# Attention with two MLPs on one core: q stored head by head, first factors in PSUM, another order of the first tile, and new slot tables

## The edit

`q_w` is stored as (head, pair, step) where it was (pair, head, step), so one DMA row is X * C elements long and not C. In the first tile q is loaded ahead of k. ScalarE copies the first two sets of left factors of each lane (`a_t` at even places, and `trees` level 1) into PSUM, and VectorE's `q_first` multiplies by these copies; the copy for lane 0 stands ahead of `clear_pads`. `make_near_masks` stands behind lane 0's `q_first` instead of ahead of everything. The load of v, and the weights behind it, wait for group 3 of lane 0 and not of lane 1. ScalarE places lane 0's near scores one level earlier and makes `w_hi` 3 one step earlier. Lane 1's group 8 stands ahead of both outputs of lane 0. For tiles 2 to 5, groups 7 and 8 move one slot earlier (in tile 3 groups 5 and 6 too).

```diff
-E_SLOTS = {1: (3, 6, 9, 13, 16, 19, 21, 24), 2: (3, 5, 8, 12, 15, 18, 21, 24), 3: (3, 6, 10, 13, 16, 19, 21, 24),
-           4: (3, 5, 9, 12, 15, 18, 21, 24), 5: (3, 7, 9, 11, 13, 16, 21, 24)}
+E_SLOTS = {1: (3, 6, 9, 13, 16, 19, 21, 24), 2: (3, 5, 8, 12, 15, 18, 20, 23), 3: (3, 6, 10, 13, 15, 18, 20, 23),
+           4: (3, 5, 9, 12, 15, 18, 20, 23), 5: (3, 7, 9, 11, 13, 16, 20, 23)}
...
-BEFORE += [[("Y", 0, 0)], [("level", 1, LEVELS)], [("Y", 0, 1)], [("Y", 1, 0), ("Y", 1, 1), ("busy", 0, 0)]]
+BEFORE += [[("level", 1, LEVELS)], [("Y", 0, 0), ("Y", 0, 1)], [("Y", 1, 0), ("Y", 1, 1), ("busy", 0, 0)]]
...
-W_BEFORE = {2: [0], 3: [1], 4: [2], 5: [3]}
+W_BEFORE = {2: [0], 3: [1], 4: [2, 3]}
...
-        q_w = sb("q_w", [128, X, 2, C])
+        q_w_heads = sb("q_w", [128, 2, X, C])
+        q_w = q_w_heads[:, :, :, :].rearrange("p s x t -> p x s t")
...
+        def first_factors(lane, side):
+            return lane_left[lane][side][:, 0:XL * C // 2]
...
                 sp.dma_start(a_t[:, cols], alpha[0:128, cols]).then_inc(ld_a[lane], 16)
-                sp.dma_start(k_t[:, cols], k[0:128, cols]).then_inc(ld_k[lane], 16)
                 sp.wait_ge(zeroed, lane + 1)
                 for hh in range(2):
                     sp.dma_start(q_early[64 * hh:64 * hh + D, xs, hh, :],
                                  q[hh * D:hh * D + D, cols].rearrange("p (x t) -> p x t", x=XL)).then_inc(ld_q[lane], 16)
+                sp.dma_start(k_t[:, cols], k[0:128, cols]).then_inc(ld_k[lane], 16)
...
                 if f == 1:
-                    sp.wait_ge(scored[1], 3)
+                    sp.wait_ge(scored[0], 3)
                     load_v(0)
...
+            def copy_first_factors(lane):
+
+                act.wait_ge(ld_a[lane], 16)
+                act.activation(first_factors(lane, 0),
+                               tree_of(lane, 0).rearrange("p (n two) -> p n two", two=2)[:, :, 0],
+                               ACT.Copy).then_inc(left_copied[lane], 1)
+                act.wait_ge(tree_made[lane], 1)
+                act.activation(first_factors(lane, 1), tree_of(lane, 1), ACT.Copy).then_inc(left_copied[lane], 1)
...
+                    if what == "level" and l == 1 and lane == 1:
+                        copy_first_factors(lane)
                     if what == "level" and l < LEVELS - 1:
                         act.wait_ge(tree_made[lane], l)
-                        if l > 2:
-                            act.wait_ge(q_grown[lane], 2 * l)
+                        act.wait_ge(q_grown[lane], 2 * l)
                         copy_left_totals(lane, l + 1)
+                    if what == "level" and l == LEVELS - 2 and lane == 0:
+                        place_near_first(lane)
...
-                    if what == "level" and l == LEVELS - 1 and lane == 0:
-                        place_near_first(lane)
...
             act.sem_inc(stored, 16)
+            copy_first_factors(0)
             act.wait_ge(zeroed, 3)
             clear_pads()
...
-                    by = tree_of(lane, side)[rows].rearrange("p (x n) -> p x n", x=xs.stop - xs.start)
+                    by = (tree_of if lane is None else first_factors)(lane, side)[rows].rearrange(
+                        "p (x n) -> p x n", x=xs.stop - xs.start)
...
                     if l == 1:
-                        dve.wait_ge(ld_a[lane], 16)
                         dve.wait_ge(ld_q[lane], 32)
+                        dve.wait_ge(left_copied[lane], 1)
                         q_first(lane, q_early, 0)
-                        dve.wait_ge(tree_made[lane], 1)
+                        dve.wait_ge(left_copied[lane], 2)
                         q_first(lane, q_early, 1)
-                        dve.wait_ge(near_masks_made, 2)
+                        if lane == 0:
+                            make_near_masks()
+                            dve.wait_ge(near_masks_made, 2)
...
-            dve.wait_ge(zeroed, 3)
-            make_near_masks()
```

More of the change, by code:

```diff
@@ L208, in attention_mlp @@
         py = psum("py", [128, 512])
-        RAW2 = [q_w[:, :, :, :].rearrange("p x s t -> p (x s t)")[:, 2 * DM * i:2 * DM * (i + 1)] for i in range(5)]
+        RAW2 = [q_w_heads[:, :, :, :].rearrange("p s x t -> p (s x t)")[:, 2 * DM * i:2 * DM * (i + 1)] for i in range(5)]
         RAW2 += [prob[:, :, :].rearrange("p h t -> p (h t)")[:, KT * TT + 2 * DM * i:KT * TT + 2 * DM * (i + 1)]
@@ L847, in q_first @@
                     rows = slice(64 * hh, 64 * hh + 64)
-                    by = tree_of(lane, side)[rows].rearrange("p (x n) -> p x n", x=xs.stop - xs.start)
+                    by = (tree_of if lane is None else first_factors)(lane, side)[rows].rearrange(
+                        "p (x n) -> p x n", x=xs.stop - xs.start)
                     dve.tensor_tensor(of_side(q_w[rows, xs, hh, :]), of_side(frm[rows, xs, hh, :]),
-                                      of_side(by) if side == 0 else by, ALU.mult).then_inc(q_grown[set_of(lane)], 1)
+                                      of_side(by) if lane is None and side == 0 else by,
+                                      ALU.mult).then_inc(q_grown[set_of(lane)], 1)
             def grow(lane, l, to_end):
@@ L920, in first_tile @@
                     dve.wait_ge(scored[lane], l + 1)
-                    dve.wait_ge(left_copied[lane], l - 1)
+                    dve.wait_ge(left_copied[lane], l + 1)
                     dve.wait_ge(masked[lane], 1 if l == 2 else l)
```

## The computation

```python
for t in range(S):                      # S = 768
    state = alpha[:, :, t, :, None] * state + einsum('bhd,bhe->bhde', k[:, :, t], v[:, :, t])
    y[:, :, t] = einsum('bhd,bhde->bhe', q[:, :, t], state)
x = y.transpose(0, 2, 1, 3).reshape(3072, 384)
h = x @ w_in1;  g = h - tanh(h);                          x = g @ w_out1      # d_ff = 2048
h = x @ w_in2;  g = max(h, 0) + alpha2 * min(h, 0);       out = g @ w_out2
```

## Baseline

| what | us |
|---|---|
| median of 3 runs (lowest, highest) | 945.19 (942.93, 945.34) |
| the profiled execution's own time | 941.82 |
| its span in the profile | 940.3 |

### One profiled run, no edit

How to read it: one execution, slowest core, us unless ns; L and a number is a source line. 1 busy time by engine, 2 the same in 40 slices (tenths; PEclk the granted TensorE clock), 3 DMA queues, 4 the chain that set the end, 5 groups by cost and what they waited for, 6 DMA issues and landing times.

```text
span 940.3 us, 24227 instructions
## 1 busy us (share of the span) xinstructions
PE 910.5 (97%) x10686; PEld 750.3 (80%) x10686; DVE 569.2 (61%) x712; ACT 308.5 (33%) x512; POOL 200.2 (21%) x190
## 2 busy tenths in 40 slices
PE   3699999999999999999999999999999999999998
PEld 2578888888888888888888888888888888888886
DVE  8779767664875676487434455555555555555553
ACT  5534542253235325322545431211211211212211
POOL 6632504241342334033304430000000000000000
PEclk9999999999999999999999999999999999999999
DMA  4283054026004500620054010010100100100000
GB/s 142 98 254 100 22 106 145 3 40 203 9 3 69 182 2 2 169 82 3 2 165 171 0 68 1 1 67 0 44 23 0 67 0 0 67 0 0 34 1 34
DMA packets 30730, 55.90 MB, mean 59 GB/s; under 512 B 3056, under 2 KB 18928, under 8 KB 28592
## 3 DMA queue, kind: packets, MB, share of 16 engines
q1 hardware_dynamic: 30640, 54.55, 19.2%
HBM read 40.90 MB, written 9.44 MB: 54 GB/s over the span
## 4 chain that ended last, share of the span: by engine, by line
PE 95%; issue 1%; DVE 1%; POOL 1%; ACT 1%; DMA 1%; SPq 0%; POOLq 0%; DVEq 0%
PE ph L643 42%; PE acc L652 14%; PE acc L654 14%; PE acc L653 14%; PE ps L476 4%; PE py L536 1%; PE ps L536 1%; POOL k_t L1079 1%; PE py L532 1%; PE ps L471 1%; PE ps L532 1%; PE ps L464 1%; DMA q_early<-q 1%; DVE q_w L849 0%; PE py L599 0%
## 5 line engine op out<-in xcount | busy, mean ns | idle before, releaser
L813 ACT ACTIVATE g_hi<-g 128x512 fp32r<-128x512 f32 x192 | 121.1, 631 | 433.3 <-PE acc L654 347.8
L1017 DVE TENSOR_TENSOR g_lo<-g,g_hi 128x512 fp32r<-128x512 f32 x192 | 142.9, 744 | 182.3 <-ACT g_hi L813 181.0
L652 PE MATMUL acc<-g_lo,w_hi 128*128 128x512 f32 x576 | 226.7, 394 | 0.0
L654 PE MATMUL acc<-g_hi,w_hi 128*128 128x512 f32 x576 | 224.4, 390 | 0.0
L653 PE MATMUL acc<-g_hi,w_lo 128*128 128x512 f32 x576 | 224.3, 389 | 0.0
L643 PE MATMUL ph<-x_hi,w_lo 128*128 128x512 f32 x576 | 165.9, 396 | 0.0
L643 PE MATMUL ph<-x_lo,w_hi 128*128 128x512 f32 x576 | 162.0, 390 | 0.4 <-DVE x_lo L887 0.4
L643 PE MATMUL ph<-x_hi,w_hi 128*128 128x512 f32 x576 | 162.2, 390 | 0.0
L652 PEld LDWEIGHTS acc<-g_lo,w_hi 128*128 128x128 f32 x576 | 108.1, 188 | 24.2 <-DVE g_lo L1017 1.7
L643 PEld LDWEIGHTS ph<-x_lo,w_hi 128*128 128x128 f32 x576 | 108.0, 188 | 23.5 <-DVE x_lo L887 0.8
L643 PEld LDWEIGHTS ph<-x_hi,w_hi 128*128 128x128 f32 x576 | 108.1, 188 | 23.1
(11 more groups left out here) (122 smaller groups left out, 587.0 us busy)
## 6 DMA issues: line engine op xcount, KB each, us to landing
v_t<-v SPq DMA_DIRECT2D x6, 1024.0 KB, 6.2
a_t<-alpha SPq DMA_DIRECT2D x5, 1024.0 KB, 5.1
k_t<-k SPq DMA_DIRECT2D x5, 1024.0 KB, 6.9
x<-x_out SPq DMA_DIRECT2D x6, 768.0 KB, 7.9
x_in<-x SPq DMA_DIRECT2D x6, 768.0 KB, 5.1
kT<-trees SPq DMA_DIRECT2D x64, 64.0 KB, 2.0
q_w<-q SPq DMA_DIRECT2D x10, 384.0 KB, 6.3
out<-prob SPq DMA_DIRECT2D x5, 768.0 KB, 3.7
```

Of the source, the lines that this page charges most:

```text
L652: pe.matmul(acc[:, m, :], w_hi[:, f, part], g_lo[:, f % 2, :], start=(f == 0), stop=False)
L654: mm = pe.matmul(acc[:, m, :], w_hi[:, f, part], g_hi[:, f % 2, :], start=False, stop=(f == NF - 1))
L813: act.activation(g_hi[:, f % 2, :], g[:, f % 2, :], ACT.Copy).then_inc(g_hi_made, 1)
L1017: dve.tensor_tensor(g_lo[:, f % 2, :], g[:, f % 2, :], g_hi[:, f % 2, :].bitcast(F32), ALU.subtract).then_inc(g_lo_made, 1)
```

## Forecast, written ahead of the run

The prediction took TensorE to bound nearly all of the time, with only the time up to the first layer able to shrink: 3 + 0.5 + 1.5 = 5 us off 945.2 gives 940.2 us, between 936.8 and 943.2 us.

## Timing with the edit

The kernel now needs 0.66% less time.

| what | before | after |
|---|---|---|
| median (lowest, highest) of 6 executions each, us | 945.63 (942.93, 946.2) | 938.97 (938.24, 939.92) |
| the profiled execution's own time, us | 941.82 | 938.95 |
| its span, us | 940.3 | 937.5 |

The ratio of after to before is 0.9934, with a 95% interval of 0.9921 to 0.9947: 6.7 us by the medians, and 2.8 us by the two profiled spans. The profiled execution of the kernel before is quicker than all six timed ones, so the two traces show only part of the gain.

The account below looks back on a forecast made before the run.

Parts of the forecast that it names:

- TensorE is busy for 90.00 us of 90, so the larger DMA runs and the new slots have nothing to free: In a 90 us stretch after the start, TensorE is full, so larger DMA runs and new slots gain 0.
- q_first from PSUM takes 2.8 us in place of 5.15, which is about 3 us of chain: First tile: lane 1's q_first products shrink, starting it 2.3 us sooner; lane 0 adds about 1 us; about 3 us together.
- the prediction's own rival: Later k, unchanged GpSimd chain, groups 7/8 stalling four tiles 0.5 us each: 946.5 us; chances 0.19 within 0.3%, 0.03 slower.
- The weights' earlier loads give 0.5 us: In the first tile, ScalarE's wait of 5.11 us, which held only side work, goes; counted as 0.5 us.
- Near scores sooner and group 8 first fill the gaps at the end of the tile, 1.5 us: End of first tile: fills TensorE's 2.92 us wait and VectorE's 4.18 us idle; VectorE's tail starts sooner; 1.5 us.

## Afterwards

### Why the prediction was right in its sum and wrong in its terms

The prediction was 940.2 us, between 936.8 and 943.2, as a sum of 5 us, all in the first tile; the measured median is 938.97 us against 945.63. The time lies in the range, but that the sum comes near 6.7 us is luck: in the two traces the first tile gave 1.55 us, and 2 to 4.3 us of the gain come from where the prediction put nothing. (Pass a is the stretch in which TensorE works tile a of the first MLP. The lead is how much sooner the changed kernel starts the same matmul.)

**"TensorE is busy for 90.00 us of 90, so the larger DMA runs and the new slots have nothing to free": this step failed.** The main cause of the result is that the slot tables and the layout of q_w together end TensorE's stops in the output products of passes 1 to 3. With the slot tables and the layout of q_w both put back the changed kernel took 943.37 us, ratio 0.9980 [0.9967, 0.9993] to the kernel before; with both it has 0.9934 [0.9921, 0.9947]. By these ratios the two together carry 0.46% of the 0.66%, about 4.3 us, and all the rest 0.2%, about 1.9 us. Put back one at a time they cost no more than any other part: 939.35 us (0.9955) with only the old tables, 939.9 us (0.9959) with only the old layout.

The 4.3 us may be too large. Five kernels with five different single parts put back all came out at 0.9955 to 0.9959, some 0.2% above the changed kernel, which was timed in another session. That five parts cost the same speaks for a difference between sessions, though no run shows it. Against their level both parts together cost 0.0021 to 0.0025, 2.0 to 2.4 us, of a whole gain that would then be some 4 us, and the traces of passes 1 to 3 show 2.6 us. So the price of the two lies between 2 and 4.3 us, at least about half of the gain either way; the changed kernel and the one with both put back would have to be timed side by side to say more.

Each covers for the other. Before, the 512-byte packets of q's load keep the DMA engines full for the first 4 of the 6 us of the output products of pass 3, and TensorE stands in the middle of a product for 0.72 and 1.3 us in its two traces (1.5 us in a third, with some of VectorE's work left out). In these three, and in the trace with both parts put back (0.99 us, at the same matmul), the instruction queue's 16 KB transfer starts 3.3 to 4.2 us into the products, and the stall is longer the later it starts. Large packets leave the DMA engines free sooner, and with the new tables the load starts 4.1 us ahead of the products and not 2.9: with either of the two, or both, the transfer starts 2.1 to 2.3 us in and TensorE does not stand, even where the transfer takes as long (1.65 us with only the old layout). That TensorE stood for want of instructions is inferred from these times and places; no row names it. The Trainium skill, Runtime: NRT & Kernel Launch, "Instruction fetch mechanics", says that each sequencer fetches its instructions through a DMA queue of its own in blocks of 16 KiB while it executes the block before. The traces agree, with transfers of that size and stalls 128 matmuls apart (a matmul and its weight load each).

The stretch from 75 to 165 us that the prediction read as full was full, but the stalls lie behind it, near 384 us and in a second trace of the same kernel also near 300 us; one window of one execution stood for five passes.

**"q_first from PSUM takes 2.8 us in place of 5.15, which is about 3 us of chain": right in the duration, wrong on the chain.** The products take 2.87 us and lane 1's first mask comes 2.7 us sooner, but further on group 8 of lane 0 starts at 35.97 us where it started at 36.10. Before, TensorE waited 2.59 us for this mask and went on at 22.86 us; now it stands 2.40 us in the middle of the group ahead, with no semaphore behind it, and goes on at 22.94 us. It also stands 2.19 and 2.07 us at 16.9 and 26.4 us, where the kernel before has 0.94 us and nothing. With the factors read from SBUF again the kernel took 939.55 us and group 8 came at 35.57 us, no later. In both kernels the last wait ahead of group 8 is for GpSimd's product into k (0.68 us each time), the chain of which the prediction's own rival said that it "stays as it is".

**"The weights' earlier loads give 0.5 us": not settled.** ScalarE's wait of 5.11 us for the second weight block is gone. With the loads put back alone the kernel took 940.18 us, ratio 0.9959 [0.9947, 0.9972], which overlaps that of the changed kernel. In that trace the loads only moved a stall of TensorE, from 22 us (2.40 to 0.21 us) to 30 us (0.76 to 2.95 us).

**"Near scores sooner and group 8 first fill the gaps at the end of the tile, 1.5 us": about right in the traces, not shown by the times.** From group 8 of lane 0 to the first layer it is 10.76 us after and 12.18 before, 1.4 us less. But of seven traces with the new end of the tile two have 12.2 us. They differ in TensorE's clock: until it steps from the lower level (1.2 GHz) to the higher, an output matmul takes 421 ns and then 273 ns, and 31 of the 128 took 421 ns in the changed kernel and 88 in these two. 57 more for 1.45 us is 25 ns each; an estimate with all traces brought to 31 gives 10.75 to 10.80 us for all seven, and 11.85 to 12.18 us for the three traces with the old end, so 1.1 to 1.4 us are the change's. The prediction left this clock out, and with one of those two traces no gain would have been seen here. With the old order alone the time was 939.56 us, ratio 0.9958 [0.9941, 0.9974]; the intervals overlap.

**What the sum left out.** Two terms of pass 0. Won, 1.9 us up to the third slot: 0.5 us at the first x_lo matmul, which waited for VectorE before; about 0.6 us because the earlier start also brought k for tile 1 ahead of TensorE; and 0.7 us in the group behind it, where TensorE stood 0.46 us before. The wait for k was 0.5 us in the quick execution and 2.1 us in two longer ones (one of them with VectorE work left out), as the load took 8.3 or 9.9 us to land. Lost: 2.1 of the 3.4 us of lead, as the last scores and the output products of tile 1 waited for VectorE. In that trace a VectorE instruction (g_lo, 0.69 us elsewhere) started 0.7 us behind a GpSimd product and took 2.38 us, and VectorE fell behind. All five traces with this late start gave back 2.1 to 2.4 us; with the old order or the old layout g_lo was not held up, and they gave back at most 0.1 us. With 11 us of VectorE's work left out of pass 0 the changed kernel gave nothing back either and took 936.45 us, but its ratio of 0.9931 [0.9909, 0.9954] is that of the changed kernel with all its work. So the loss is real in the profiled execution; whether most timed ones have it is open.

The rival named ("groups 7 and 8 in their new slots stall the layers by 0.5 us in each tile") did not come: in passes 1 to 3 the lead only grew. Its price was also added up wrongly: four times 0.5 us on 945.2 us makes 947.2 us and not 946.5.

### What to carry to other kernels

Transfers that no instruction waits for can still cost time on a full TensorE, through what seems to be its own instruction supply: a stall put down to issue in the middle of a group is to be laid beside the DMA busy row and the start of the instruction queue's transfer. When two parts of a change may cure the same stall, undo them together as well as one by one; here neither alone cost more than any other part, and together they were about half to two thirds of the gain. Time the changed kernel again in every session in which parts of it are undone. And when the timed median lies well above the profiled time, take a second trace before reading a whole pass as full.

### What the runs showed of the hardware

- The kernel before varies by 4 to 5 us between executions at a mean granted clock of 0.996 to 1.0 (941.85 to 946.24 us in 19 of one session). Its second trace and the one with some of VectorE's work left out, both longer, differ from the quick one in the landing of one load of k (9.9 us for 8.3) and in stalls in the middle of products. The latter, after a wait of 2.07 us, also had a granted clock of 0.50 for 3.4 us and lost 0.7 us by it. In the last session the executions at 0.996 to 0.998 took 945.21 to 947.48 us, against a median of 944.27 us.
- The first tile ran at TensorE's lower clock level up to its output matmuls (about 43 us), though the clock row of the profile reads 9 there: a score matmul took 241 ns, as under a granted clock of 0.50 at 63 us in one trace, and 196 ns at 1.00. The step up came after 31 to 88 of the 128 output matmuls, and moved the first layer by up to 1.45 us.
- TensorE stood up to 2.95 us (29.5 us in the trace with the loads put back) with no semaphore behind it, at fixed matmuls of the program, 128 apart, with one 16 KB instruction transfer of 0.9 to 1.8 us ahead of each.
- A VectorE instruction of 8 columns with two SBUF operands took 1.26 us beside a GpSimd product of 2.02 us (54.52 and 53.73 us in the trace of the changed kernel with VectorE's load taken away), so here cutting its columns did not cut its wait.
